# Retention attention and two expert layers on one core: weight chunks sent later, placing ahead of the gates, and one turn moved

**Trace summary.** How to read it: one execution, slowest core, us unless ns; L and a number is a source line. 1 busy time by engine, 2 the same in 40 slices (tenths; PEclk the granted TensorE clock), 3 DMA queues, 4 the chain that set the end, 5 groups by cost and what they waited for, 6 DMA issues and landing times.

```text
span 391.9 us, 7520 instructions
## 1 busy us (share of the span) xinstructions
PE 375.9 (96%) x2864; PEld 340.3 (87%) x2864; DVE 267.2 (68%) x518; ACT 171.1 (44%) x217; POOL 79.5 (20%) x69
## 2 busy tenths in 40 slices
PE   4999999879999999999999999999999999999994
PEld 3888888668998899889989889989989899898983
DVE  2877777772999899999876648665583645647340
ACT  2344543524245324433533536644454555436410
POOL 1010000060331433242515051303122030020202
PEclk9999999999999999999999999999999999999999
DMA  7999999759999999999902189976676476330100
GB/s 268 357 376 380 375 330 404 247 205 390 388 390 389 391 388 379 344 327 364 348 2 74 39 287 387 344 243 225 196 252 228 156 284 200 136 144 1 54 0 35
DMA packets 57267, 101.18 MB, mean 258 GB/s; under 512 B 7684, under 2 KB 19844, under 8 KB 57104
## 3 DMA queue, kind: packets, MB, share of 16 engines
q1 hardware_dynamic: 48032, 86.05, 61.6%
q0 software_dynamic: 4128, 11.04, 8.1%
q10 hardware_dynamic: 5072, 3.61, 2.8%
HBM read 89.58 MB, written 12.68 MB: 261 GB/s over the span
## 4 chain that ended last, share of the span: by engine, by line
PE 92%; DMA 4%; ACT 2%; issue 1%; POOL 0%; SPq 0%; DVE 0%; ACTq 0%; POOLq 0%; DVEq 0%
PE ps_h L1408 39%; PE ps_y L1443 30%; PE ps_s L1275 4%; PE ps_u L1287 3%; PE ps_r L1321 3%; PE ps_o L1308 3%; PE ps_y L1455 3%; PE ps_t L1377 3%; PE ps_o L1300 2%; DMA x_rows<-rows 2%; DMA table<-in_consts 1%; DMA xg<-x_rows,slot_id 1%; ACT w_hi L723 0%; PE ps_e L1368 0%; ACT x_f L728 0%
## 5 line engine op out<-in xcount | busy, mean ns | idle before, releaser
L983 DVE TENSOR_TENSOR w_lo<-raw,w_hi 128x2048 fp32r<-128x2048 f32 x48 | 109.3, 2287 | 24.9 <-ACT w_hi L723 24.5
L723 ACT CAST w_hi<-raw 128x2048 fp32r<-128x2048 f32 x48 | 90.6, 1901 | 7.0 <-PE ps_y L1443 5.7
L1408 PE MATMUL ps_h<-x_f,raw 128*128 128x128 f32 x768 | 89.0, 276 | 1.4 <-ACT x_f L728 1.4
L1408 PEld LDWEIGHTS ps_h<-x_f,raw 128*128 128x128 f32 x768 | 87.8, 192 | 2.8 <-issue 1.0
L1443 PE MATMUL ps_y<-w_hi,h_hi 128*128 128x512 f32 x176 | 71.3, 405 | 0.0
L994 DVE SCALAR_TENSOR_TENSOR h_lo<-ps_h,h_hi 128x512 fp32r<-128x512 f32 x48 | 33.1, 690 | 55.8 <-ACT h_hi L732 55.7
L732 ACT ACTIVATE h_hi<-ps_h 128x512 fp32r<-128x512 f32 x48 | 28.7, 598 | 94.3 <-PE ps_h L1408 94.3
L1443 PE MATMUL ps_y<-w_hi,h_lo 128*128 128x512 f32 x176 | 69.0, 392 | 0.0
L1443 PE MATMUL ps_y<-w_lo,h_hi 128*128 128x512 f32 x176 | 68.6, 390 | 0.0
L536 POOL DMA_INDIRECT xg<-x_rows,slot_id x22 | 31.0, 1410 | 147.3 <-PE ps_t L1377 54.4
L1443 PEld LDWEIGHTS ps_y<-w_hi,h_lo 128*128 128x128 f32 x176 | 33.0, 188 | 7.3
(11 more groups left out here) (177 smaller groups left out, 401.9 us busy)
## 6 DMA issues: line engine op xcount, KB each, us to landing
raw<-in_moe_w SPq DMA_DIRECT2D x64, 1024.0 KB, 7.8
q_t<-in_q_cols SPq DMA_DIRECT2D x16, 192.0 KB, 6.0
k_t<-in_k_cols SPq DMA_DIRECT2D x16, 192.0 KB, 6.0
x_rows<-rows ACTq DMA_DIRECT2D x8, 384.0 KB, 7.5
out<-zero SPq DMA_DIRECT2D x1, 3072.0 KB, 13.1
k_in<-in_k_rows SPq DMA_DIRECT2D x15, 192.0 KB, 6.5
v_in<-in_v_rows SPq DMA_DIRECT2D x15, 192.0 KB, 6.4
w_wide<-w_next SPq DMA_DIRECT2D x1, 2048.0 KB, 15.6
```

The source lines that it names most:

```text
L723: nc.scalar.copy(w_hi[c], raw[:, 4 * job.par + c, :]).then_inc(hi_done[c], 1)
L983: nc.vector.tensor_tensor(w_lo[c], raw[:, 4 * job.par + c, :], w_hi[c].bitcast(F32), ALU.subtract).then_inc(lo_done[c], 1)
L1408: last = pe.matmul(dst, wt[:, kk * QF + fb * P:kk * QF + (fb + 1) * P], xt[:, kk, :], start=(kk == 0 and z == 0), stop=(kk == KD - 1 and z ...
```

**Starting point.**

| what | value |
| --- | --- |
| time, median of three runs | 394.23 us |
| the profiled execution, its time and its span | 393.67 us, 391.9 us |
| TensorE busy | 375.9 us, 96% |
| VectorE busy | 267.2 us, 68% |
| ScalarE busy | 171.1 us, 44% |
| granted TensorE clock | 1.00 in the whole span |
| DMA | 101.18 MB, mean 258 GB/s; 386 to 409 GB/s from 69 to 74 us |
| chunk cast on ScalarE (w_hi), mean | 1.90 us |
| chunk remainder on VectorE (w_lo), mean | 2.29 us |
| h_lo on VectorE, mean | 0.69 us |
| output of expert 0 (yo) on VectorE | 0.74 us |
| issue of chunks 2 and 3 of job 1, of w_wide, of the next chunk | 82.0, 82.4, 83.0, 87.25 us |
| end of the first gather, start of the first job's hidden half | 81.92, 83.39 us |
| second count of ranks on TensorE, transposes of the router weights before it | at 73.97 us; 72.74 to 73.34 us |

**Computes.**

```python
state = gamma * state + einsum('bhd,bhe->bhde', k[:, :, t], v[:, :, t])   # for t in 768 steps
y[:, :, t] = scale * einsum('bhd,bhde->bhe', q[:, :, t], state)
x = y.transpose(0, 2, 1, 3).reshape(1536, 512)

# layer 1
do_compute = x @ w_skip > 0
xc = x[do_compute]
e_idx = argmax(xc @ w_gate)
gate_w = softmax(xc @ w_gate)[e_idx]
out[do_compute] = xc + gate_w * (relu(xc @ w1[e]) @ w2[e])     # e = e_idx, other rows: out = x

# layer 2, on the rows of layer 1
e_idx = argmax(x @ w_gate2)
h = relu(einsum('ecd,edf->ecf', disp, w1_2))                    # at most 384 rows an expert
out = gate_w * einsum('ecf,efd->ecd', h, w2_2)[e_idx, pos]
```

**Change tried.** Four chunks in place of six are sent during attention. When the first gather has landed, w_wide is sent first, and then the four chunks of job 1. The gates of the first nine groups are no longer computed between ranks and placing, but with those of the last three, after the last placing. The rows that `last_rows` finds are taken from the ids and after the gates. And for the first job of the third part, the turn stands between the two output halves, as for all others.

```diff
-WEIGHTS_DURING = 6
+WEIGHTS_DURING = 4
...
                     elif m == WEIGHTS_DURING:
                         hold(sp, gathered[0], r * 96 + 16)
+                        sp.wait_ge(w_stored, 16)
+                        sp.wait_ge(chunk_used[1], r * RUN + 2)
+                        sp.dma_start(w_wide[:].rearrange("p e d -> p (e d)"), w_next.rearrange("e d -> (e d)").partition_broadcast(P)
+                                     ).then_inc(w_wide_in, 16)
                     load_part(jobs[m // 4], m % 4)
-                sp.wait_ge(w_stored, 16)
-                sp.wait_ge(chunk_used[1], r * RUN + 2)
-                sp.dma_start(w_wide[:].rearrange("p e d -> p (e d)"), w_next.rearrange("e d -> (e d)").partition_broadcast(P)
-                             ).then_inc(w_wide_in, 16)
...
             ranks(0, EARLY, route, 1)
-            gates(gate, 0, EARLY, route, exp_done[0], 1)
             dve.wait_ge(rank_ready[0], 1)
...
             place(slots0, P, rank, range(EARLY, G), slots_ready[0])
-            gates(gate, EARLY, G, route, exp_done[0], 2)
+            gates(gate, 0, G, route, exp_done[0], 2)
...
-                found = ps_e[:, 0:NID * E].rearrange("p (v e) -> p v e", v=NID)
-                chain.step(nc.vector.tensor_copy(last_at[:], found[:, 0, E - LATE:]))
-                chain.step(nc.vector.tensor_tensor(last_at[:], last_at[:], found[:, 1, E - LATE:], ALU.add))
+                chain.step(nc.vector.tensor_copy(last_at[:], slot_id0[:, 0, E - LATE:]))
+                chain.step(nc.vector.tensor_scalar(last_at[:], last_at[:], -float(N), None, ALU.add))
...
                 find_ids(1, slot_id0, ids_ready[0], chain)
-                last_rows(chain)
                 gate_parts(gate, chain)
                 carry_gates(carried_g, hot_b[:], gates_carried[0])
                 dve.wait_ge(gates_mapped[0], r + 1)
                 find_gates(1, slot_gate0, gates_placed[0], chain)
+                last_rows(chain)
...
                     output(this, 2, late_count if this.at == E else None)
-                    if this.at != E + 1:
-                        turn(nxt)
+                    turn(nxt)
                     output(this, 3)
-                    if this.at == E + 1:
-                        turn(nxt)
```

**Forecast.** TensorE, busy in 96% of the span, was taken as the bound, so its idle time counts. 394.2 - 1.6 (way into the experts) - 0.65 (turn) + 5.5 (expert 1) = 397.4 us, range 393.3 to 399.2.

**Outcome.** New time over old: 1.0112, so slower.

The changed kernel takes 398.31 us, the median of six runs (396.84 to 398.72); the kernel before took 393.52 us beside it (392.72 to 394.23, six runs). The ratio is 1.0112, with a 95% interval of 1.0091 to 1.0134: slower by about 4.4 us (4.8 us by the medians). The profiled execution has a span of 395.6 us, against 391.9 before.

The account below looks back on a forecast made before the run.

Parts of the forecast that it names:

- the three terms: TensorE's idle time: entry to the experts -1.6 us, expert 1 +5.5, turn of the third part's first rows -0.65.
- The wait at expert 1: At expert 1's output: chunk 2 lands at 99.9, output starts at 107.9, TensorE ready at 102.3; new stall of 5.6 us.
- The way into the experts: Before the experts: last rows land before 75, ids near 75.7 release the first gather; everything after moves forward about 1.6 us.
- The slow start: Behind the first gather: the first 2 MB take 11.2 us to land, so the wide weights land near 92.0.
- The line on VectorE: At expert 1, after chunk 2 lands: cast, remainders, expert 0's output and h_lo stand in line, 7.95 us.
- The turn: At the third part's first rows: the copy, 0.59 us plus hand-overs, is hidden; 0.65 us less.
- Never won back: After expert 1: the 5.6 us stall stays in the total, as later experts are bound by TensorE.
- The other side: At expert 1: chunks 2 and 3 land about 5 us earlier, no stall, 391.9 us; faster by over 0.2% had chance 0.17.

Follow-up runs that it names:

- a sixth chunk in the gap: Changed kernel with five chunks during attention, a sixth once the last rows of x landed, two behind the first gather, wide weights last: 392.66 us, ratio 0.9978.

**Why the prediction was right.**

397.4 us was forecast as slower than the kernel before, and 398.31 us was measured. By the ratio the loss is 4.4 us, where 3.2 were expected. The mechanism is the one that was forecast: the store of the last rows lands sooner and the first gather moves forward, and then expert 1's weights come too late. Its sizes fit in part by luck, and so does the total. The wait at expert 1 was put at 5.6 us, 1.2 too many, and the lower clock behind it, 2.1 us, at nothing; the two errors have opposite signs. In the profiles the three terms are -1.53, -0.88 and +6.52 us, +4.1 in all, where -1.6, -0.65 and +5.5 were forecast.

The main cause: 2 MB of weights more have to pass the DMA queue after the first gather, with the 2 MB of the wide router weights ahead of expert 1's four chunks. From 90 us on the DMA engines are full (DMA share 1.04 and above, 385 to 400 GB/s), chunk 2 of expert 1 lands at 98.8 us, and TensorE waits 4.4 us for the h_lo (remainder of the hidden rows) that stands behind it on VectorE. The cause was shown by undoing its two halves. With six chunks during attention the same kernel took 392.74 us (ratio 0.9964) with the order kept and 390.90 us (0.9933) with it undone; with four chunks it took 398.31 and 395.74 us (1.0112 and 1.0057). The number of chunks is worth 0.0124 to 0.0148 of the time, 5 to 6 us net of what the gather gains, and the order 0.0031 to 0.0055, 1 to 2 us; with six chunks the intervals of the two orders overlap. The new sending put alone into the kernel before took 400.29 us (1.0161).

Point by point:

- **The way into the experts, forecast 1.6 us shorter.** It held in this pair of profiles: 1.53 us. The mechanism is as told: the store of the last rows lands in 2.7 in place of 5.95 us, and the ids, 0.67 us sooner because they are formed ahead of the gates (the placing), release the gather. But 11.26 us, the time from store to first copy in the profile of before, is the longest of six profiles of kernels with six chunks during attention and the zeros where they were (10.63 to 11.26, mean 10.84). Five profiles with four or five chunks and the placing, and nothing sent beside the gather, have a mean of 9.84 (9.73 to 10.01). On average it is a gain of 1.0 us, so 0.5 us of the 1.53 belongs to this pair. Without the placing it did not appear in the one profile there is: with the new sending alone the time was 11.29 us, with the ids 4.79 us after the store's issue and a gather of 4.49 us in place of 3.6. Why that gather was longer is not known. The Trainium skill has a sentence on this, in "DMA: Bandwidth & Descriptors", section "Issuing engines are not separate DMA queues": transfers started by different engines end up on the same 16 DMA engines and interleave. The traces agree: the store goes out on ScalarE's queue, and chunks on SyncE's queue made it 5.95 us long instead of 2.7.

- **The wait at expert 1, forecast 5.6 us.** It measured 4.4 us. (The sum of the forecast takes 5.5 for it, 0.1 less than its own working.) The chunks were forecast 1.1 us too late (chunk 2: 99.9 forecast, 98.8 measured), as the difference of two larger errors. The wide weights, which went first, were put at 92.0, since the first 2 MB after the gather had taken 11.2 us to land before, and landed at 89.5. Chunk 0 was to follow 2.65 us behind them and followed 4.0 us behind, at 93.45. From 86 to 90 us the gathers for the next experts held 41% of the DMA engines' time, and the whole moved 282 to 287 GB/s. The slow start was forecast for the first 2 MB alone; here it reached into the third. From chunk to chunk it was 2.65 us as forecast (93.45, 96.1, 98.8). The Trainium skill, in "DMA: Bandwidth & Descriptors", section "Queues, rings and completion order", states that on each engine the descriptors of one queue are taken in ring order; the traces agree, as the chunks land one after another in the order in which they were issued. The line on VectorE was forecast at 7.95 us from chunk 2's landing, and measured 106.67 - 98.82 = 7.85.

- **The clock, left out of the sum.** This is the term that was missing, put at nothing without a reason. After the wait the granted clock was 0.50 until about 111 us, and the 12 matmuls behind it took 4.94 us. With eight unused matmuls in the wait, the clock stayed 1.00 and the 12 took 2.84 us: 2.1 us. The whole kernel then took 396.66 us (1.0088), only 0.9 us less by the ratios, with intervals that overlap (1.0091 to 1.0134 and 1.0067 to 1.0110). The late chunks had also made VectorE late: it worked with hardly a pause from 100.3 to 120 us, and at expert 2 TensorE, now 1.5 us sooner there, waited 0.68 us for it. The Trainium skill has this in "TensorE: Matmul & The Clock Gate", section "HAM oscillation — how this bites in real kernels": a wait for DMA between stretches of matmuls throttles the array, and the next stretch starts cold. The traces agree with it here, 1.00 to 0.50.

- **The turn, forecast 0.65 us.** The profile shows 0.88 us. The sum had counted the wait for the copy (0.66 us). The rest is in the next 32 matmuls, which take 3.84 us of the chain behind that pause and 3.57 us right behind other matmuls. Put alone into the kernel before, it took 392.69 us (0.9973).

- **Never won back.** From the copy of job 2 to that of job 9 both kernels take 95.10 us. TensorE bounds that stretch, and a delay at its beginning passes through it whole.

- **The other side.** It rested on chunks 2 and 3 landing 5 us sooner than reckoned. They were 1.1 us sooner, far from enough: TensorE was ready at about 102.2, and chunk 2 would have had to land at 94.3.

The forecast took the number of chunks and their order together, and did not say which carries the loss. With the order alone undone, the wait did not vanish: it moved to expert 2 (2.8 us, and the clock behind it), since the bytes ahead of its chunk 2 are the same either way.

What stays open is the part of the placing where six chunks are sent during attention. Alone it took 392.19 us (0.9976), about 0.9 us less. In the profiles the rows of x landed 4.8 to 5.95 us after their issue with six chunks, and the ids come 4.79 us after it without the placing, 4.1 with it: sometimes the ids are last, mostly the rows. At most 0.67 us can come from that, and the profile with the placing alone shows none of it (10.77 us from store to first copy, 10.69 with the turn alone).

The version to take from here has the moved turn and the placing ahead of the gates, and leaves the sending as it was: six chunks, the wide weights last. It took 390.90 and 391.32 us in two comparisons (0.9933 and 0.9942), faster than both kernels.

**What to carry to other kernels.**

When transfers are moved out of a busy stretch, add up the bytes that then stand ahead of each tile that is waited for next, not only of the first: here the gather gained 1 to 1.5 us, and 2 MB more behind it cost 5 to 6 us net at expert 1 or, in another order, at expert 2. A transfer that nobody needs soon goes behind those with a deadline. And where a change makes the bounding engine wait for microseconds, count the clock that it loses beside the wait: 2.1 us on top of 4.4 here. Then ask which engine is late as well: VectorE was, and keeping the clock up gave back only 0.9 us of the 2.1.

**What the hardware showed that was not expected.**

The granted clock also fell at the start of the first hidden half in three of fourteen profiles (six chunks with the wide weights first, sending alone, placing alone): it read 0.50 from 84 to 86 us, and the 64 matmuls took 9.03 us in place of 7.41. TensorE had waited 1.4 to 2.0 us for the gather and 0.8 us for the copy there. The same waits left the clock at 1.00 in other profiles, 1.34 us in the kernel before and 2.0 us in the one with a sixth chunk in the gap. So this loss of 1.6 us comes and goes between executions. It may be part of why one kernel's times are spread over 2 to 3 us; that was not tested. Attention adds to the spread: the last store is issued at 70.08 us in one profile and at 71.62 in another.

The landing of 2 MB is no fixed price. As two weight chunks just behind the first gather they took 11.6 us from the first issue to the last landing (82.0 to 93.6); as the wide weights in one transfer, at the same place, 8.5 to 9.3 us in four profiles, with the next 1 MB another 4.0 us behind in the changed kernel. Where hardly any gather traffic ran beside them, two chunks took 5.4 us (93.45 to 98.82).
